# Sliding-window attention by pairs of heads ahead of and beside two split-precision networks, on one core

**Trace summary.** How to read it: one execution, slowest core, us unless ns; L and a number is a source line. 1 busy time by engine, 2 the same in 40 slices (tenths; PEclk the granted TensorE clock), 3 DMA queues, 4 the chain that set the end, 5 groups by cost and what they waited for, 6 DMA issues and landing times.

```text
span 712.6 us, 9127 instructions
## 1 busy us (share of the span) xinstructions
PE 690.7 (97%) x3330; PEld 560.2 (79%) x3336; DVE 326.1 (46%) x672; ACT 299.2 (42%) x679; POOL 232.0 (33%) x179
## 2 busy tenths in 40 slices
PE   7898999999899999999999999999999999999998
PEld 4676887888778877888887878888888888888886
DVE  7795766676665566446554732111221122211121
ACT  3685555655554555446455551112421122411122
POOL 4473124554521354327488660002400010400011
PEclk7999999999999999999999999999999999999999
DMA  8653223535231231214355341000220001400001
GB/s 219 190 147 102 70 66 91 174 111 161 75 98 50 78 108 46 74 45 132 90 163 161 106 144 32 1 0 30 79 99 1 0 16 30 148 16 0 1 16 59
DMA packets 63132, 57.52 MB, mean 81 GB/s; under 512 B 4688, under 2 KB 47696, under 8 KB 63088
## 3 DMA queue, kind: packets, MB, share of 16 engines
q1 hardware_dynamic: 62928, 56.68, 27.2%
q10 hardware_dynamic: 160, 0.26, 0.1%
HBM read 53.77 MB, written 3.15 MB: 80 GB/s over the span
## 4 chain that ended last, share of the span: by engine, by line
PE 81%; DVE 8%; ACT 3%; DMA 3%; POOL 2%; issue 2%; DVEq 0%; ACTq 0%; POOLq 0%
PE bank L474 23%; PE bank L476 22%; PE bank L475 22%; PE bank L536 4%; PE bank L514 2%; PE bank L499 2%; POOL weight_low_early L885 2%; PE bank L541 1%; DVE half_activated L723 1%; PE bank L500 1%; DMA weight_stage<-in_w_val 1%; DVE q_cut L620 1%; DVE x_low L715 1%; ACT weight_high_early L810 1%; DMA weight_stage<-in_w_in 1%
## 5 line engine op out<-in xcount | busy, mean ns | idle before, releaser
L885 POOL TENSOR_TENSOR weight_low_early<-weight_stage,weight_high_early 128x512 fp32r<-128x512 f32 x119 | 161.9, 1365 | 389.5 <-ACT weight_high_early L810 389.0
L730 DVE TENSOR_TENSOR g_full<-bank,half_activated 128x512 f32<-128x512 f32 x84 | 58.0, 691 | 189.1 <-PE bank L476 161.8
L474 PE MATMUL bank<-x_high,weight_high_early 128*128 128x512 f32 x312 | 127.1, 408 | 2.9 <-issue 2.4
L476 PE MATMUL bank<-x_high,weight_low_early 128*128 128x512 f32 x312 | 122.6, 393 | 0.0
L475 PE MATMUL bank<-x_low,weight_high_early 128*128 128x512 f32 x312 | 122.5, 393 | 0.0
L845 ACT CAST g_high<-g_full 128x512 fp32r<-128x512 f32 x84 | 51.9, 618 | 111.1 <-DVE g_full L730 110.6
L735 DVE TENSOR_TENSOR g_low<-g_full,g_high 128x512 fp32r<-128x512 f32 x84 | 72.3, 860 | 48.7 <-ACT g_high L845 47.9
L810 ACT CAST weight_high_early<-weight_stage 128x512 fp32r<-128x512 f32 x119 | 72.4, 615 | 35.1 <-PE bank L476 10.9
L779 ACT ACTIVATE prob<-neg_scores,neg_max 128x260 f32<-128x260 f32 (+1 forms) x96 | 47.4, 493 | 80.9 <-DVE neg_max L661 80.4
L474 PE MATMUL bank<-g_high,weight_high_early 128*128 128x512 f32 x192 | 79.6, 415 | 0.0
L476 PE MATMUL bank<-g_high,weight_low_early 128*128 128x512 f32 x192 | 75.3, 392 | 0.0
(11 more groups left out here) (92 smaller groups left out, 1062.6 us busy)
## 6 DMA issues: line engine op xcount, KB each, us to landing
weight_stage<-in_w_mid SPq DMA_DIRECT2D x42, 256.0 KB, 2.7
weight_stage<-in_w_in SPq DMA_DIRECT2D x40, 256.0 KB, 2.7
weight_stage<-in_w_out SPq DMA_DIRECT2D x20, 256.0 KB, 2.6
weight_stage<-in_w_gate SPq DMA_DIRECT2D x18, 256.0 KB, 2.8
weight_stage<-in_w_val SPq DMA_DIRECT2D x18, 256.0 KB, 2.9
q_raw<-in_qT SPq DMA_DIRECT2D x30, 128.0 KB, 3.0
out<-out_stage SPq DMA_DIRECT2D x12, 256.0 KB, 2.1
k_raw<-in_kT SPq DMA_DIRECT2D x16, 165.0 KB, 3.0
```

The costliest lines, as they stand in the source:

```text
L474: ten.matmul(dst, lhs[0], rhs[0], start=first, stop=False)
L476: return ten.matmul(dst, lhs[1], rhs[0], start=False, stop=last)
L730: vec.tensor_tensor(gfull[:, i, :], bk[:, :], half[:, i, :], ALU.max if net == 0 else ALU.mult).then_inc(sem["s_full"], 1)
L885: gps.tensor_tensor(slot_low[slot], wstage[:, n % STAGES, :], slot_high[slot].bitcast(F32), ALU.subtract).then_inc(sem["s_weight_low"], 1)
```

**Timings so far.**

- time, median of 3 runs: 713.95 us (713.14 to 715.16)
- the profiled execution: its time, its span: 715.2 us, 712.6 us
- busy TensorE, VectorE, ScalarE, GpSimd: 690.7, 326.1, 299.2, 232.0 us
- TensorE's share of the chain that ended last: 81%
- TensorE's clock, mean granted: 0.99 of full speed
- HBM traffic: 53.77 MB read, 3.15 MB written

**Task.**

```python
scores = (q @ k^T) / sqrt(64);  keep = (key < n_sink) | (0 <= query - key < window)
a = softmax(where(keep, scores, -1e9));  x = (a @ v) as 1536 tokens x 512
h = x @ w_in                       # 512 x 2048
g = where(h >= 1, h, where(h <= -1, 0, (h + 1)**2 / 4))
x = g @ w_mid                      # 2048 x 512
out = (sigmoid(x @ w_gate) * (x @ w_val)) @ w_out    # 512 x 1536 (twice), 1536 x 512
```

**Modification.**

- Jobs go by pairs of heads (`per` = 2): in a tile, both heads of a pair for each batch segment, then the next pair. Weighing, sinks, normalisation, transpose to x and its cut are done once per pair (128 columns of x, `kc`), and each is placed in the order by a table of lags (`ALONE`, `BESIDE`).
- `xT` and `cut_x` are gone: the high part of x is cast, and the low part subtracted, straight from the PSUM bank, after attention and after the first network (`leave`); `xh` and `xl` hold all tokens.
- The first two products of the first tile begin with `kc` 0 to 2 and take `kc` 3 afterwards.
- Queries are loaded once, to 64 partitions (before, twice, to 128); the low part goes to the upper partitions, for jobs 0 and 1 on VectorE, for the others on GpSimd. Keys come by two transfers, one for each half of the partitions. Values come per pair, three buffers.
- All copies of transposed probabilities are ScalarE's. The fillers between the units are gone: 8 + 3 ahead of the first unit (before 16, then one after each unit). Five weights are cast in the first tile's attention, by VectorE.
- Job 0 is loaded and cut in two pieces; the masks and the flag take fewer steps; late weight slots are 18, before 19.

```diff
-EARLY, LATE, STAGES, GDEPTH, PTN, OUTS = 13, 19, 3, 3, 3, 4
-FILLERS, FILL_BANK = 16, 5
+EARLY, LATE, STAGES, GDEPTH, PTN, OUTS, VALUES = 13, 18, 3, 3, 3, 4, 3
+EARLY_QUERIES = 2
+FILLERS, LATER_FILLERS, FILL_BANK = 8, 3, 5
+ALONE = dict(scores=0, neg=.5, exp=1, high_q=.1, high_k=.1, low_q=.6, low_k=.6, load=1, gather=1.9, turn_sinks=3.2, copy_sinks=3.5, weigh_sinks=4.3, turn=2.1, copy=2.5,
+             weigh=4, norm=4.6, turn_x=6.3, high_x=6.6, low_x=7.1, values=4.1, sinks=1.5)
+BESIDE = dict(scores=0, neg=.1, exp=.2, high_q=.5, high_k=.5, low_q=1.75, low_k=1.75, load=1.8, gather=3, turn_sinks=6, copy_sinks=6.1, weigh_sinks=9, turn=5.25,
+              copy=5.3, weigh=8.5, norm=9.1, turn_x=10.5, high_x=10.6, low_x=10.7, values=8.6, sinks=9.1)
+FIRST_STAGES, FIRST_CUTS = (8, 10, 12), (17, 21, 25, 29, 33)
...
-        self.jobs = [(s, hb) for s in range(len(self.segments)) for hb in range(self.hpb)]
+        self.jobs = [(s, kc * self.per + n) for t in range(self.nt) for kc in range(self.kc)
+                     for s in range(len(self.segments)) if self.segments[s][0] == t for n in range(self.per)]
...
+            if last and j == geo.jobs_of(t, kc)[-1]:
+                place(at, "norm", pair)
+                place(at, "turn_x", action=lambda kc=kc: self.turn_x(t, kc))
+                place(at, "high_x", t, kc)
+                place(at, "low_x", t, kc)
...
-        self.layout = {"S": [0, 4], "T": [2, 6], "O": [3, 7]}
+        self.layout = {"S": [0, 4, 1], "T": [2, 6], "O": [3, 7], "X": [5]}
...
-        for m, (_, what, action) in enumerate(early):
+        early.append((.5, 1, lambda: self.add("later_masks")))
+        for n, at in enumerate(FIRST_STAGES):
+            early.append((at, 6, lambda n=n: self.add("stage", n)))
+        for at in FIRST_CUTS:
+            early.append((at, 6, self.cut_weights))
+        for _, _, action in sorted(early, key=lambda a: a[0:2]):
             action()
-            if m == 0:
-                self.add("later_masks")
-            if what == 4:
-                self.add("fill")
-            if m >= 20 and m % 8 == 5 and self.can_cut():
-                self.cut_weights()
-        for _ in range(3):
-            if self.can_cut():
-                self.cut_weights()
-        self.cut_x(0, 0)
...
-            for kind in geo.kinds[net][:-1]:
-                self.up(net, t, f, kind)
-            self.queued.add(("up", net, t, f))
+            if (net, t) == (0, 0) and f < 2:
+                if f == 0:
+                    self.up(net, t, 0, "in", 0, geo.kc - 1)
+                    self.up(net, t, 1, "in", 0, geo.kc - 1)
+                self.up(net, t, f, "in", geo.kc - 1)
+            else:
+                for kind in geo.kinds[net][:-1]:
+                    self.up(net, t, f, kind)
...
+                elif kind == "low_x":
+                    t, kc = at
+                    own.wait_ge("s_x_high0", t * KC + kc + 1)
+                    vec.tensor_tensor(x_low(t, kc), bank[order.bank[("turn_x", t, kc)]][:, :],
+                                      x_high(t, kc).bitcast(F32), ALU.subtract).then_inc(sem["s_x_low0"], 1)
...
+                elif kind == "high_x":
+                    t, kc = at
+                    own.wait_ge("s_turned_x", t * KC + kc + 1)
+                    sca.copy(x_high(t, kc), bank[order.bank[("turn_x", t, kc)]][:, :]).then_inc(sem["s_x_high0"], 1)
...
+                elif kind == "leave" and at[0] == 0:
+                    net, t, j = at
+                    own.wait_ge("s_down", order_down(order, geo, net, t, j))
+                    sca.copy(x_high(t, j), bank[order.down_banks[j]][:, :]).then_inc(sem["s_x_high1"], 1)
...
-                for rows in (slice(0, HD), slice(HD, 2 * HD)):
-                    syn.dma_start(kraw[rows, i, 0:nk], kT[h][:, k0 * KB:k0 * KB + nk]).then_inc(sem[f"d_k{i}"], 16)
+                for n, (_, _, k1, k2) in enumerate(geo.cuts_of(j)):
+                    for rows in (slice(0, HD), slice(HD, P)):
+                        syn.dma_start(kraw[rows, i, k1:k2], kT[h][:, k0 * KB + k1:k0 * KB + k2]).then_inc(
+                            sem[landed("k", 32, j, n)[0]], 16)
```

More of the change, by code:

```diff
@@ L55, in job, with values_of, jobs_of, last_job @@
         return s, hb, t, b, qbs, max(qbs[0] - 1, 0)
+    def values_of(self, t):
+        found, place = [], 0
+        for s, (tt, b, qbs) in enumerate(self.segments):
+            if tt == t:
+                k0 = max(qbs[0] - 1, 0)
+                found.append((s, b, k0, place, qbs[-1] - k0 + 1))
+                place += qbs[-1] - k0 + 1
+        return found
+    def jobs_of(self, t, kc):
+        return [j for j, (s, hb) in enumerate(self.jobs) if self.segments[s][0] == t and hb // self.per == kc]
+    def last_job(self, s):
+        return max(j for j, (x, _) in enumerate(self.jobs) if x == s)
     def last_unit(self, j):
@@ L65, in with_sinks, with pair_of, place_of, sinks_in @@
         return sum(bool(self.outside(self.job(i)[4])) for i in range(j + 1))
+    def pair_of(self, j):
+        s, hb = self.jobs[j]
+        return self.segments[s][0] * self.kc + hb // self.per
+    def place_of(self, j, n):
+        s, hb, t, b, qbs, k0 = self.job(j)
+        return b * self.nb + qbs[n] - t * self.tb
+    def sinks_in(self, b):
+        return max(len(self.outside(s[2])) for s in self.segments if s[1] == b)
+    def sinks_of(self, pair):
+        jobs = [j for j in self.jobs_of(*divmod(pair, self.kc)) if self.outside(self.job(j)[4])]
+        return jobs, [self.place_of(jobs[0], n) for n in self.outside(self.job(jobs[0])[4])]
+    def cuts_of(self, j):
+        nq, nk = self.keys_of(j)
+        if j > 0:
+            return [(0, nq, 0, nk)]
+        return [(0, 2 * P, 0, 2 * KB), (2 * P, nq, 2 * KB, nk)]
+    def cut_before(self, j, n=0):
+        return j + 1 if j > 0 else n
+    def cut_until(self, j, n):
+        return j + 2 if j > 0 else 1 + n // 2
     def keys_of(self, j):
@@ L199, in attention, with place @@
         due = []
[L201 to L204, removed]
+        def place(at, stage, *what, action=None):
+            due.append((at + lag[stage], len(due), action if action else lambda: self.add(stage, *what)))
         for m, u in enumerate(units):
             j, n = geo.units[u]
-            at = m * pace
-            due.append((at, 0, lambda u=u: self.scores(u)))
-            if n == 0 and j + 1 < len(geo.jobs):
[L211 to L219, removed]
@@ L220, in attention @@
-        end = (len(units) - 1) * pace + weigh_lag
-        for kc in range(geo.kc):
-            due.append((end + x_lag * (kc + 1), 5, lambda kc=kc: self.turn_x(t, kc)))
+            at, kc, b = m * pace, geo.jobs[j][1] // geo.per, geo.job(j)[3]
+            pair = t * geo.kc + kc
+            outside, last = geo.outside(geo.job(j)[4]), u == geo.last_unit(j)
+            place(at, "scores", action=lambda u=u: self.scores(u))
+            place(at, "neg", u)
+            place(at, "exp", u)
+            if n == 0 and j + 1 < len(geo.jobs):
+                begin = at + (2 * pace if j == 0 else 0)
+                for stage in ("high_q", "high_k", "low_q", "low_k"):
+                    place(begin, stage, j + 1)
+                if j + 3 < len(geo.jobs):
+                    place(begin, "load", j + 3)
@@ new lines, in attention @@
+            if n == 0 and j == geo.jobs_of(t, kc)[0] and pair <= geo.nt * geo.kc - VALUES:
+                place(at, "values", pair + VALUES - 1)
+            if outside and b not in self.sinks_seen:
+                self.sinks_seen.add(b)
+                place(at, "sinks", b)
+            if last and outside:
+                place(at, "gather", j)
+            place(at, "turn", action=lambda u=u: self.turn_prob(u))
+            place(at, "copy", u)
+            place(at, "weigh", action=lambda u=u: self.weigh(u))
@@ new lines, in attention @@
+            if last and j == geo.sinks_of(pair)[0][-1]:
+                place(at, "turn_sinks", action=lambda pair=pair: self.turn_sinks(pair))
+                place(at, "copy_sinks", pair)
+                place(at, "weigh_sinks", pair)
+            if last and j == geo.jobs_of(t, kc)[-1]:
[3 more added lines that the diff above has]
+                place(at, "low_x", t, kc)
@@ L287, in down @@
             self.steps_down += 1
-            if final:
+            if final and net == 0:
+                self.emptied[b] = ("s_x_low1", t * geo.kc + j + 1)
+                self.add("leave", net, t, j)
+            elif final:
                 who = "scalar" if j % 2 == 0 else "vector"
@@ L446, in weight_parts, with values_landed, landed, load_q @@
             return slot_high[slot][:, cols], slot_low[slot][:, cols]
[L448 to L456, removed]
+        def values_landed(pair):
+            return sum(32 * len(geo.values_of(p // KC)) for p in range(pair % VALUES, pair + 1, VALUES))
+        def landed(what, by, j, n):
```

(97 more changed lines are left out.)

563 lines of the change are left out of this document (258 added, 305 removed).

**Forecast.** The prediction took TensorE to bound almost the whole run from the first product at 64.20 us on. Gains of 6, 5, 2 and 2 us sum to 15: 714 - 15 = 699 us, between 690 and 711.

**After the run.** About level: a run takes 0.36% less time than it did.

The changed kernel takes 711.06 us (median of 20 executions, 705.93 to 715.36), the kernel before 714.39 us (median of 20, 712.44 to 715.80): a ratio of 0.9964, 95% interval 0.9947 to 0.9981. It is faster by a third of a per cent, where 2% was forecast. The profiled execution took 710.74 us with a span of 708.9 us.

The account below looks back on a forecast made before the run.

Parts of the forecast that it names:

- GpSimd's added work: Low parts of the queries, which GpSimd gets as well: named as a smaller danger, without a size.
- First scores earlier by 2 us: Ahead of 14.17 us: the shorter chain of masks and the first job in two pieces give 2 us, an estimate.
- First tile's attention shorter by 6 us: First tile's attention alone, 14.17 to 59.76 us: some 40 us of ScalarE work become about 38, about 6 us less.
- Hand-over to the products shorter by 5 us: Last normalisation to first product: transposes per pair and products starting on three quarters of x save about 5 us.
- Seams shorter by 2 us: At the tile and network seams: the copy to xT and the cut of x go, about 2 us less.
- The rival, that the clock falls without fillers and the time becomes 720 us: First tile's attention: small matmuls double, the stretch grows by some 15 us, the time is 720 us; slower had 0.08.

**Why the prediction was wrong.**

The direction was right, the size was not: 699 us was forecast and 711.06 measured. Ahead of the networks' products the changed kernel gained 15.0 us where 13 were forecast (part of that agreement is luck, as the terms below show), and behind the first product it lost 11.3 us again, where the forecast had a gain of 2.

**Main cause.** TensorE idles for 16.1 us among the first 816 large matmuls of the networks (those with attention beside them) where it idled for 5.0 us before the change. Two of the places are the redesign's own. A kernel with both mended took 703.99 us, a ratio of 0.9863 (0.9837 to 0.9889) to the kernel before, where the change alone has 0.9964 (0.9947 to 0.9981):

- *The start of the products.* Three quarters of the first two products (12 large matmuls each) are issued ahead of x's last quarter. When that quarter arrives both products end almost together, and the third waits for a PSUM bank, that is, for relu, square and combination of the first one (2.2 us; 4.3 us idle in the first 48 large matmuls). With those two products in plain order 3.3 of them go and the kernel takes 708.6 us. The order won nothing in return: the first product starts 2.1 us after the last weighing either way.
- *The hand-over of each pair.* Beside the products one PSUM bank takes a pair's weighed values and then its transposed x. So between the last weighing of one pair and the first of the next (3.5 places of three large matmuls in the order; within a tile 3.1 to 4.0 us in the trace, and 6.4 at the longest) stand, one after another: normalisation on VectorE, transposes on TensorE, a cast on ScalarE, a subtraction on VectorE. Before, the transposes came once per tile. TensorE waits in four of the eight hand-overs beside products, 4.3 us, each time ahead of the transposes for the normalised x and never for the bank itself. One of the four (0.84 us) is at the end of a tile, where the kernel before had such waits too (1.0 us). Whether a bank of its own for x, and so a looser order, would help was not tried. The timeline of the changed kernel at the longest of these waits (start, duration; in brackets the idle time before, and for what):

```profile
115.30 0.80 DVE L798 SCALAR_TENSOR_TENSOR half_activated<-half_activated 128x512 f32<-128x512 f32 x1 [1.25 <-ACT half_activated L912]
...
116.13 0.69 DVE L805 TENSOR_TENSOR g_full<-bank,half_activated 128x512 f32<-128x512 f32 x1
...
116.74 0.52 DVE L769 TENSOR_SCALAR row_inverse<-row_sum 128x8 f32<-128x8 f32 x1
...
117.30 0.20 DVE L772 RECIPROCAL row_inverse<-row_inverse 128x8 f32<-128x8 f32 x1
...
117.53 0.69 DVE L778 TENSOR_TENSOR x_tokens<-bank,row_inverse 128x512 f32<-128x512 f32 x1
...
118.28 0.66 PE L655 MATMUL bank<-identity,x_tokens 128*128 128x128 f32 x4 [1.95 <-DVE x_tokens L778]
```

VectorE has no idle time from 115.30 on: two steps of the network's activation stand ahead of three steps of the normalisation, and TensorE waits behind all five. With the add and the reciprocal done ahead of the last weighing the longest such wait was 1.15 us, all of them together 2.1, and the kernel took 709.48 us. The profiled execution of the change also has 3.4 us at the lower clock right after this wait, which costs about 1.7 us; with the early inverse there was none there. It came in two of the four profiled executions whose longest wait was 1.8 us or more, so it isn't certain to follow.

**What stays open.** With both places mended TensorE still idles for 11.8 us behind the first product (16.7 with the change alone, 5.8 before it). Waits for the maxima of the scores grew from 1.3 to 5.1 us, the largest single part of the growth, and those for copies of transposed probabilities from 2.7 to 4.4. With the low parts of the queries given back from GpSimd to VectorE the former were 3.5 us, so GpSimd's added work is a part; the time of that kernel (709.98 us, ratio 0.9952, 0.9926 to 0.9977) can't be told from the change's. One instance in the changed kernel:

```profile
185.12 2.96 POOL L988 TENSOR_TENSOR weight_low_early<-weight_stage,weight_high_early 128x512 fp32r<-128x512 f32 x2
...
187.12 1.52 DVE L810 TENSOR_TENSOR g_low<-g_full,g_high 128x512 fp32r<-128x512 f32 x1 [0.69 <-ACT g_high L921]
...
188.56 0.41 DVE L751 CUSTOM_DVE_ANT_0 neg_scores<-bank,bias_rest 128x260 f32<-128x260 f32 x1
...
189.13 0.41 PE L609 MATMUL bank<-identity,prob 128*128 128x128 f32 x2 [1.62 <-DVE neg_max L751]
```

GpSimd begins with these two weights 2.5 us after the cast of the first had ended (182.57), since query and key work (1.28 and 1.61 us) stands ahead of them; VectorE's subtraction of two SBUF tensors beside them then takes 1.52 us, and the maximum behind it is late. Between 60 and 312 us the same subtraction takes 0.69 us when GpSimd is idle and 1.01 us on average when it isn't (18 and 13 instances; before the change 0.69 and 1.21, 21 and 10). So these subtractions lost more time in sum before the change (5.2 us) than after it (4.2), and can account for the longer waits only by where they now fall. The Trainium skill, "SBUF — State Buffer", section "🔬 SBUF: two separate sides", says that such an instruction and GpSimd's take turns on a shared pair of ports. The trace agrees, in that only subtractions beside GpSimd's work are longer. The rest of these waits is not explained, and neither is the spread of the changed kernel's executions: the slowest (715.36 us) had a mean clock of 0.998.

**The terms, one by one.**
- *First scores earlier by 2 us:* 8.91 to 6.60 us, 2.3.
- *First tile's attention shorter by 6 us:* from the first scores to the last weighing 50.0 became 40.5 us, 9.5. It was priced by ScalarE's sum of work, "some 40 us" that become about 38. No row has these 40: ScalarE was busy for 32.6 us between 14 and 60 us, and 2 us off its work are not 6 off the stretch. So the term was a guess, and it was too small. The fillers' absence alone is worth 3.3 us in a profile of the changed kernel with them put back (and one bank fewer for the scores), and VectorE, busy for 28.40 of 32 us before, is busy for 17.13 of 24 now.
- *Hand-over to the products shorter by 5 us:* 5.3 became 2.1 us, 3.2. The transposes per pair and x's quarters waited for one by one are what is left to have given that (neither was tried alone); putting three quarters of two products ahead gave none of it and cost 3.3 us of idle time behind the first product.
- *Seams shorter by 2 us:* this is the step that failed. It held that TensorE is all but never idle from the first product on, with the stretch behind 420 us, where no attention runs, as its measure, and looked beside attention only for what goes; new waits there stood at nothing, without a reason, though GpSimd's added work was named as a danger. TensorE's waits at the old seams between the first network's tiles came to 1.0 us in all, so there was little to win; a hand-over that had happened once per tile was now made four times, and TensorE's idle time beside attention went from 5.0 to 16.1 us. The result for everything behind the first product was 11.3 us longer instead of 2 us shorter.
- *The rival, that the clock falls without fillers and the time becomes 720 us:* not what happened in the profile of the change (6.8 us at the lower level at the start, before it 10.2), though it did in an execution of nearly the same code (20.5 us). In the kernel before, the fillers alone were worth 4.7 us: without them it took 719.13 us, with 23.9 us more at the lower level; the stretch grew by 3.3 us in that profile and not by the 15 of the forecast's rival. In the changed kernel, putting them back made it 713.18 us.

**What to carry to other kernels.**

When a stage is cut into more and smaller hand-overs beside the bounding engine, write down for each the chain of steps on other engines that must fit between the last reader of a buffer and its next writer, and compare it with the time between them; steps that depend on nothing late (here an add and a reciprocal) go ahead of that window. When the order of work is changed to start early, check that the start does come earlier (here it did not), and look at what the engine has left to do while the first result goes through the next engines. Price a gain ahead of a bound stage and the effect on that stage itself separately, and count the bounding engine's idle time in both.

**What the runs showed of the hardware.**

- TensorE's clock is at 0.50 or 1.00 of full speed; at the lower level TensorE got through 45 matmuls in 10 us, at the full one through 76 of much the same work. How long it stays low at the start differs among profiled executions of kernels whose first 50 us are the same or nearly so: 6.8, 10.2, 13.7 and 20.5 us, or none at all in the one with both places mended. Even so its first product came at 49.39 us, beside 49.20 with 6.8 us at the lower level and 54.98 with 20.5.
- Fillers between units are worth 4.7 us in one order of work (714.44 us with them, 719.13 without) and cost about 2 us in another (713.18 with them, where also one bank of the scores is gone, 711.06 without).
- From the start of a large matmul that follows a small one to the start of the next matmul it is 0.31 us, against 0.23 behind another large one (medians in both kernels), so each group of small matmuls between large ones costs some 0.08 us more than its own time.
